# An opening in another order, with products of zeros between the first scores, and other steps for the later attention tiles

**Profiler page.** How to read it: one execution, slowest core, us unless ns; L and a number is a source line. 1 busy time by engine, 2 the same in 40 slices (tenths; PEclk the granted TensorE clock), 3 DMA queues, 4 the chain that set the end, 5 groups by cost and what they waited for, 6 DMA issues and landing times.

```text
span 665.0 us, 8714 instructions
## 1 busy us (share of the span) xinstructions
PE 644.0 (97%) x3212; PEld 524.3 (79%) x3212; DVE 381.4 (57%) x680; ACT 202.5 (30%) x500; POOL 183.8 (28%) x248
## 2 busy tenths in 40 slices
PE   3989899999999999999999999999999999999998
PEld 2679768787888888787787888888888888888886
DVE  6665787766487622567666467742266663377510
ACT  3863443532244200434433224410122210144100
POOL 4641434414221222414142421111212222211110
PEclk9979999999999999999999999999999999999999
DMA  9435162233322433341322323243322224333301
GB/s 308 143 104 202 65 204 95 55 105 103 108 85 98 148 96 132 95 130 56 91 66 79 96 96 95 96 147 97 136 95 88 71 78 144 96 96 95 96 0 64
DMA packets 29850, 70.70 MB, mean 106 GB/s; under 512 B 8176, under 2 KB 10864, under 8 KB 29808
## 3 DMA queue, kind: packets, MB, share of 16 engines
q1 hardware_dynamic: 28080, 66.99, 31.7%
q10 hardware_dynamic: 1728, 3.15, 1.3%
HBM read 66.98 MB, written 3.15 MB: 105 GB/s over the span
## 4 chain that ended last, share of the span: by engine, by line
PE 83%; issue 8%; POOL 4%; DVE 2%; ACT 2%; DMA 1%; SPq 0%; POOLq 0%; DVEq 0%
PE mlp L319 19%; PE mlp L321 18%; PE mlp L320 18%; PE scores L430 3%; PE scores L431 3%; PE scores L429 3%; POOL probs L1005 2%; PE scores L278 2%; PE turns L286 2%; PE attn_out L431 2%; PE attn_out L430 2%; PE turns L430 2%; PE turns L431 2%; PE attn_out L429 2%; PE turns L429 2%
## 5 line engine op out<-in xcount | busy, mean ns | idle before, releaser
L319 PE MATMUL mlp<-x_hi,w_hi 128*128 128x512 f32 (+1 forms) x512 | 198.0, 387 | 0.0
L1031 POOL TENSOR_SCALAR w_hi<-w_raw 128x1024 fp32r<-128x1024 f32 x108 | 116.1, 1079 | 287.9 <-PE mlp L321 200.3
L731 DVE TENSOR_TENSOR w_lo<-w_raw,w_hi 128x1024 fp32r<-128x1024 f32 x108 | 145.4, 1349 | 85.3 <-POOL w_hi L1031 85.3
L321 PE MATMUL mlp<-x_hi,w_lo 128*128 128x512 f32 (+1 forms) x512 | 192.8, 377 | 0.0
L320 PE MATMUL mlp<-x_lo,w_hi 128*128 128x512 f32 (+1 forms) x512 | 192.8, 376 | 0.0
L319 PEld LDWEIGHTS mlp<-x_hi,w_hi 128*128 128x128 f32 x512 | 96.4, 188 | 19.8 <-issue 3.6
L321 PEld LDWEIGHTS mlp<-x_hi,w_lo 128*128 128x128 f32 x512 | 96.3, 188 | 17.8
L320 PEld LDWEIGHTS mlp<-x_lo,w_hi 128*128 128x128 f32 x512 | 96.5, 188 | 16.1
L1005 POOL TENSOR_SCALAR probs<-probs,row_inv 128x184 f32<-128x184 f32 x96 | 48.7, 523 | 78.7 <-DVE row_inv L771 78.7
L832 DVE SCALAR_TENSOR_TENSOR elem<-elem,s_col 128x512 f32<-128x512 f32 x48 | 43.4, 909 | 34.6 <-ACT elem L600 34.6
L319 PE MATMUL mlp<-hid_hi,w_hi 128*128 128x512 f32 x144 | 58.3, 405 | 0.0
(11 more groups left out here) (107 smaller groups left out, 787.1 us busy)
## 6 DMA issues: line engine op xcount, KB each, us to landing
w_raw<-in_w_up SPq DMA_DIRECT2D x60, 512.0 KB, 3.5
w_raw<-in_w_down SPq DMA_DIRECT2D x24, 512.0 KB, 3.5
w_raw<-in_w_down SPq DMA_DIRECT2D x24, 384.0 KB, 2.9
kT<-in_k_t SPq DMA_DIRECT2D x8, 400.0 KB, 5.1
qT<-in_q_t SPq DMA_DIRECT2D x12, 256.0 KB, 4.5
v_all<-in_v_t SPq DMA_DIRECT2D x8, 384.0 KB, 7.3
out<-elem ACTq DMA_DIRECT2D x12, 256.0 KB, 2.1
v_a<-in_v_win SPq DMA_DIRECT2D x12, 128.0 KB, 3.5
```

Source lines behind the costliest of these rows:

```text
L319: pe.matmul(acc, wh, hi, start=first, stop=False)
L321: return pe.matmul(acc, wl, hi, start=False, stop=final)
L731: dve.tensor_tensor(w_lo[n % RING][:, :, :], w_raw[n % RING][:, :, :], w_hi[n % RING][:, :, :].bitcast(F32), ALU.subtract).then_inc(w_lo_r ...
L1031: pool.tensor_scalar(w_hi[n % RING][:, :, :], w_raw[n % RING][:, :, :], 1.0, 0.0, ALU.mult, ALU.add).then_inc(w_hi_ready, 1)
```

**Timings so far.**

- median of 3 runs: 667.43 us (664.55 to 668.86)
- the profiled execution, its own time: 666.78 us
- its span, first to last instruction: 665.0 us
- PE busy: 644.0 us, 97% of the span
- DVE, ACT, POOL busy: 381.4, 202.5, 183.8 us

**Task.**

```python
scores_l = scale * q @ k.T            # kept where |i - j| < 16
scores_s = scale * q @ k_max.T + log(32)   # k_max: maximum of each block of 32 keys
a = softmax(concat(scores_l, scores_s))
attn = a @ concat(v, v_mean)          # v_mean: mean of each block of 32 values
x = attn / rms(attn) * rms_g
h = silu(x @ w_gate) * (x @ w_val)    # 512 -> 1536
x2 = h @ w_out                        # 1536 -> 512
g = s * relu(x2 @ w_in)**2 + b        # 512 -> 2048
out = g @ w_out2                      # 2048 -> 512
```

**Modification.** What it does, part by part:

- SP issues the first queries right behind the first block of keys instead of behind the second.
- DVE begins with a memset of zeros over one row block of `x_lo1`, before its four other memsets. PE multiplies this block with itself (`keep_busy`, 128x512, 28 products into banks that are not in use): 9 before the first scores, 5, 3 and 3 between the four pairs, 2 after the last, 4 and 2 later. Nothing reads the results.
- The scores of tile 0 are made pair by pair (`first_scores`), each into banks of its own, as soon as that pair's keys are ready, instead of two pairs at a time; DVE's masks follow pair by pair.
- The hand-written order of the opening is another one on PE, ACT, DVE and POOL; `pv` takes two pairs at a time instead of one; DVE takes over half of the copies of the turned probabilities; two columns of `rstd` alternate instead of one.
- `BASES` changes: chunk 0 from 6, 22, 38, 54 to 10, 25, 40, 55, chunk 1 from 2, 19, 36, 53 to 2, 17, 32, 50; the turns of tile 4 come one step later than the table says (`turns_at`).

```diff
-    BASES = ((6, 22, 38, 54), (2, 19, 36, 53), ())
+    BASES = ((10, 25, 40, 55), (2, 17, 32, 50), ())
...
+        def first_banks(j):
+
+            return ((SC[0], SC[1]), (M[0], M[1]), (M[2], M[3]), (PT, O))[j]
...
+        def turns_at(c, s, j):
+
+            return [tau for tau in at_step(c, s, T_AT[j]) if tau > TILES] + [tau for tau in at_step(c, s, T_AT[j] + 1)
+                                                                            if tau == TILES]
...
             load_k(0, 0)
+            load_q(0)
             load_k(0, 1)
-            load_q(0)
             load_k(0, 2)
...
+            def first_scores(j):
+                if j == 0:
+                    pe.wait_ge(q_loaded[0], 16)
+                pe.wait_ge(k_win_ready, j + 1)
+                pe.wait_ge(sums_ready, j + 1)
+                for e in range(2):
+                    rows, c0 = slice(e * D, (e + 1) * D), j % 2 * SW
+                    last = pe.matmul(first_banks(j)[e][:, c0:c0 + KW], qT[0][rows, j, :], k_win[rows, j, 0:KW],
+                                     start=True, stop=True)
                 last.then_inc(scores_ready, 1)
...
+            def keep_busy(bank, n):
+
+                for _ in range(n):
+                    pe.matmul(bank[:, :], x_lo[1][:, 0, 0:P], x_lo[1][:, 0, :], start=True, stop=True)
...
-            early_scores(0, 0)
-            early_scores(0, 1)
+            pe.wait_ge(blank_done, 1)
+            keep_busy(O, 9)
+            first_scores(0)
+            keep_busy(O, 5)
+            first_scores(1)
+            keep_busy(O, 3)
+            first_scores(2)
+            keep_busy(O, 3)
+            first_scores(3)
+            pe.wait_ge(masked, NPAIR - 1)
+            keep_busy(M[3], 2)
+            early_turn(0, 0)
             early_scores(1, 0)
-            early_turn(0, 0)
+            early_turn(0, 1)
             early_scores(1, 1)
-            early_turn(0, 1)
+            early_turn(0, 2)
+            early_turn(0, 3)
+            keep_busy(O, 4)
             turn_v_sums(0)
             early_scores(2, 0)
-            early_turn(0, 2)
-            early_turn(0, 3)
-            pv(0, (0,))
-            pv(0, (1,))
-            pv(0, (2,))
-            pv(0, (3,))
+            keep_busy(O, 2)
             early_turn(1, 0)
             early_turn(1, 1)
-            pv(1, (0,))
-            pv(1, (1,))
+            pv(0, (0, 1))
+            pv(0, (2, 3))
+            early_scores(2, 1)
...
             max_k(0, 0)
             max_k(0, 1)
             dve.wait_ge(setup_done, MASKS)
             early_mask(0, 0)
             max_k(0, 2)
+            early_mask(0, 1)
             max_k(0, 3)
-            early_mask(0, 1)
-            sum_v(0, 0)
             early_mask(0, 2)
             invert_sums(0, 0)
             early_mask(0, 3)
+            sum_v(0, 0)
             sum_v(0, 1)
+            invert_sums(0, 1)
```

More of the change, by code:

```diff
@@ L98, in attention_moe_program @@
         squares, sq_half, sq_sum = sb("squares", [P, NPAIR, P]), sb("sq_half", [P, 2, P]), sb("sq_sum", [P, P])
-        mean_eps, rstd, warm = sb("mean_eps", [P, 1]), sb("rstd", [P, 1]), sb("warm", [P, 1])
+        mean_eps, rstd, warm = sb("mean_eps", [P, 1]), sb("rstd", [P, 2]), sb("warm", [P, 1])
         xn = [sb(f"xn{i}", [P, KC, P]) for i in range(2)]
@@ L357, in attention_steps @@
                 for j in range(NPAIR):
-                    for tau in at_step(c, s, T_AT[j]):
+                    for tau in turns_at(c, s, j):
                         if j == 0:
@@ L448, in early_scores @@
                 else:
-                    after(pe, masked, NPAIR * (t - 1) + 2 * g + 2)
+                    pe.wait_ge(masked, g + 1)
                     scores(t, g, (SC, M[0:2])[g])
@@ L454, in early_turn @@
                 if t < 2:
+                    if t == 0:
+                        pe.wait_ge(masked, (NPAIR, NPAIR - 1)[j % 2])
                     if j < 2:
@@ L647, in _ @@
             exp_pair(1, 0)
+            exp_pair(1, 1)
+            copy_pT(0, 2, turns[0])
+            exp_pair(1, 2)
             act.wait_ge(zeros_done, ZEROS)
@@ L755, in mask_pair @@
                 pair = NPAIR * tau + j
-                dve.wait_ge(scores_ready, pair // 2 + 1)
+                dve.wait_ge(scores_ready, j + 1 if tau == 0 else scored_until(tau) + j // 2 + 1)
                 after(dve, p_turned, pair - NPAIR + 1)
@@ L870, in attention_steps @@
                     scale_x(tau)
+            turns = (PT, M[2])
+            dve.memset(x_lo[1][:, 0, :].bitcast(F32), 0.0).then_inc(blank_done, 1)
             for at in (v_b[0][:, :, :, :], v_b[1][:, :, :, :], v_a[0][ODD_SUMS:P, 1], v_a[1][ODD_SUMS:P, 1]):
@@ L899, in _ @@
-            invert_sums(1, 0)
-            invert_sums(1, 1)
             early_mask(2, 0)
             early_mask(2, 1)
+            invert_sums(1, 1)
+            w_low(1)
+            copy_pT(1, 0, turns[0])
+            copy_pT(1, 1, turns[1])
+            invert_sums(2, 0)
+            early_mask(2, 2)
+            copy_pT(1, 3, turns[1])
+            early_mask(2, 3)
             sum_squares(0)
-            w_low(1)
+            invert_sums(2, 1)
+            copy_pT(2, 0, PT)
             add_eps(0)
-            early_mask(2, 2)
@@ L920, in _ @@
             early_mask(3, 3)
-            w_low(2)
+            sum_squares(2)
             invert_sums(3, 1)
-            sum_squares(2)
             silu(EARLY_PIECES[0])
             add_eps(2)
+            w_low(2)
+            copy_pT(3, 2, PT)
             times_value(EARLY_PIECES[0])
-            h_low(EARLY_PIECES[0])
+            w_low(3)
             scale_x(2)
             silu(EARLY_PIECES[1])
+            sum_squares(3)
+            times_value(EARLY_PIECES[1])
+            add_eps(3)
@@ L930, in _ @@
             x_low(2)
-            w_low(3)
-            times_value(EARLY_PIECES[1])
-            sum_squares(3)
-            h_low(EARLY_PIECES[1])
-            add_eps(3)
             silu(EARLY_PIECES[2])
+            h_low(EARLY_PIECES[0])
             times_value(EARLY_PIECES[2])
             scale_x(3)
-            h_low(EARLY_PIECES[2])
+            h_low(EARLY_PIECES[1])
             x_low(3)
@@ L942, in _ @@
             times_value(EARLY_PIECES[3])
+            h_low(EARLY_PIECES[2])
             h_low(EARLY_PIECES[3])
@@ L1009, in inverse_rms @@
                 pool.wait_ge(eps_added, tau + 1)
-                pool.tensor_tensor(rstd[:, :], mean_eps[:, :], minus_half[:, :], ALU.pow).then_inc(rstd_ready, 1)
+                after(pool, rstd_spread, tau - 1)
+                pool.tensor_tensor(rstd[:, tau % 2:tau % 2 + 1], mean_eps[:, :], minus_half[:, :], ALU.pow).then_inc(rstd_ready, 1)
             def used(n):
```

133 lines of the change are left out of this document (59 added, 74 removed).

**Effect.** Faster: a run takes 1.4% less time than it did.

The changed kernel takes 657.36 us (median of 4 runs, 657.1 to 657.8) where the kernel before takes 666.51 in the same set (median of 4). The ratio is 0.986, with a 95% interval of 0.983 to 0.990: 9.2 us or 1.4% less. The forecast was 659.1 us in 655.5 to 664.5.

A forecast was written before the change was run, and what follows sets the result against it. PE was taken as the bound, nearly always busy after 65 us, so gains lay in the opening and the end was counted on PE alone. Terms summed to -8.3 us: profiled 658.5, median 659.1 us, range 655.5 to 664.5.

The forecast's parts named there:

- start of PE: Opening: PE starts with zeros at about 1.4 us instead of 6.46 us, -5.1 us.
- products of zeros: Opening on PE: 28 added products, 14 at the low clock and 14 at the high, cost +8.9 us.
- values by two pairs: First four tiles on PE: fewer changes between full and half width save 0.76 us a tile, -3.0 us.
- clock: Opening on PE: zeros raise the clock early and it holds, so work done at the low clock shrinks, -7.2 us.
- idle up to 65 us: PE's idle time in the first 65 us falls from 6.4 to 4.2 us, -2.2 us.
- later steps: Tiles after the opening: new steps remove some waits and add others, +0.3 us, from -2 to +3.
- C: Rival, opening: clock rises only near 21.6 us because zeros do not raise it; 662.8 us, chance 0.08.
- E: Rival, opening: zeros do not count as work and the clock stays low until about 35 us; 671 us, chance 0.05.
- rival B: Opening: the clock rises early but falls once more, as at 35.3 us, +2.7; 661.8 us, chance 0.13.
- the likeliest case: Whole kernel: the sum as it stands, clock up early and no later fall; 659.1 us, chance 0.58.
- Rival F: Opening: new waits replace the old ones and the fills, little but the values' gain stays; 665 us, chance 0.04.
- Case D: Tiles 4, 5, 7, 9 and the stage boundary: later steps cost their full 3 us or more; 662 us, chance 0.12.

The follow-up runs named there:

- e1: The changed kernel without its 28 products of zeros: 657.77 us, ratio 0.986 to the kernel before.
- g3: The changed kernel with only the first nine of its 28 products of zeros: 657.84 us, ratio 0.986 to the kernel before.
- f2: The changed kernel with the first tile's scores waiting for key windows two pairs at a time, all products of zeros kept: 661.21 us.
- g1: The changed kernel without products of zeros and with the first tile's scores waiting for two pairs of key windows at a time: 660.56 us.
- e3: The changed kernel with the values of each pair taken by itself instead of two pairs together: 659.37 us, ratio 0.988 to the kernel before.
- e4: The kernel before with a zeroed buffer and 22 products of zeros, 14 ahead of the first scores and 8 between the two groups: 664.10 us.
- g2: The changed kernel with tile 2's last two maxima put back behind tile 0's sum of squares and mean on VectorE: 662.41 us.
- e2: The changed kernel with the old steps of tiles 4 to 11 and tile 4's third turns where they were: 658.67 us.
- f3: The kernel before with only the new steps of tiles 4 to 11 and tile 4's third turns a step later: 665.79 us.

**Why the forecast held, and where its reasons did not.**

**The sum.** -8.3 us was forecast against the profile, -9.4 of span measured. Term by term, read from the trace after:

| term | forecast | measured |
|---|---|---|
| start of PE | -5.1 | -5.0 (1.43 against 6.46) |
| products of zeros | +8.9 | +9.0 (3.65 for the first nine, some 0.28 each for the rest) |
| values by two pairs | -3.0 | -2.8 (0.35 for two pairs, eight times) |
| clock | -7.2 | -8.1 (what is left of busy time: -1.9 = 9.0 - 2.8 - 8.1) |
| idle up to 65 us | -2.2 | -2.2 (65 - 59.33 - 1.43 = 4.2) |
| later steps | +0.3 | -0.2 (7.9 against 8.1 us) |

The rest of the 9.4 is rounding and the end of the span. The clock's line is no measurement of its own, it is what the other two lines leave of PE's busy time. As a ledger of PE's time the sum is right in every line. As a story of causes it is not, and in this the forecast's hit is partly luck: terms that trade against each other were each put near their size.

**What failed: "the end can be counted on PE alone".** Four of the terms are one closed loop. Without the zeros the start gives only -1.1 (5.38 us), the products 0, the clock rises 12 us later (9.0 - 5.3 = 3.7 us more busy time), the idle time besides the start grows by 1.1: the sum is the same to 0.3, and so is the time (e1, g3). The forecast did say, in its idle term, that the other engines' chain sets the pace at the high clock, but it still had 8.9 us of products as a cost that an earlier clock had to earn back, and its rivals C and E turned on whether the zeros raise the clock. They do, and it matters little: up to 21 us PE waits for the softmax whatever its clock is (e1 and g3 have it low until 16 and from 8 to 18 us). Zeros at the low clock in the way of scores cost something (0.7 to 2.4 us, f2 against g1), but not the 3.7 and 12 us more than the forecast that the rivals C and E put on them; that far their prices, worked out on PE alone, look too high. No run has all the zeros and a clock that rises only at 21 us or later.

**The fall at 35 us (rival B).** It is gone from the trace and from the mean clock of all four executions, as the likeliest case had it, but "the last fills and denser values" are not why. e1 has no fills and no fall, e3 has the old values and no fall, e4 has the zeros and the fall, g2 has the zeros and the denser values and gets the fall back by two masks in another place. What goes with the fall is PE's waiting: between 24 and 35 us PE's longest wait is 0.27 us in the changed kernel and in e1, and 1.38 and 1.31 us in g2. The Trainium skill's rule that was weighed against it (TensorE: Matmul & The Clock Gate, Part 4: PE-mode transpose: transposes don't count as a busy PE in the same way) would have had the clock fall in the new order too. The trace doesn't agree. PE's transposes alone (products with `ident`) in the stretch from 24 to 31.8 us, in the changed kernel and in g2:

```profile
24.00:31.80 7.80, 2.82 (x16) 1.00 0.37 89
```

```profile
24.00:31.80 7.80, 1.61 (x9) 1.00 0.30 84
```

Without them PE is busy 7.07 - 2.82 = 4.25 us in the changed kernel and 5.86 - 1.61 = 4.25 us in g2. By the rule the two stretches are alike, but one ends in a fall of the clock and the other doesn't; they differ in the transposes and in the waits. A sharper pair is g3 just ahead of its fall at 8.10 us, where PE makes no transpose, and as long a stretch of the changed kernel, first as a whole and then its transposes alone:

```profile
4.70:8.10 3.40, 1.73 (x11) 0.79 (x9) 2.69 (x7) 0.65 (x3) 1.48 (x6) 1.00 1.02 359
```

```profile
28.10:31.50 3.40, 2.90 (x26) 2.35 (x25) 3.33 (x14) 2.52 (x8) 3.07 (x6) 1.00 0.38 96
```

```profile
28.10:31.50 3.40, 1.65 (x10) 1.00 0.38 96
```

With 1.73 us of other work the clock fell in g3; with only 2.90 - 1.65 = 1.25 us of it, and 1.65 us of transposes, it held in the changed kernel. These rows speak for transposes counting like other work. No run here has transposes alone.

**The idle term** was right to 0.1 us, its places in part: 0.50 at the first turn (0.3 forecast), 0.25 for the key window (0.6), 0.54 at tile 1's turn together with 1.20 for tile 2's scores (1.3 in one place), 0.55 at tile 3's second turn (0.7). The waits forecast at the next two turns (0.7) and for the root and `x1_lo_ready` (0.6) did not come, and one of 0.47 for the second window of keys (7.49 us) was not foreseen. The fourth pair was masked at 11.6 us (12.1 forecast).

**Rival F, the order gives nothing (0.04):** the opposite. The order is where the gain is: 4.2 to 5.0 us for the place of two maxima (g2), 2.8 us for the first tile pair by pair (g1 against e1), 1.4 to 2.0 for the values, about 1 for the later steps, 0 for the zeros. Each was taken out of the changed kernel alone, so they can overlap, and their sum (9 to 11) need not be 9.2. Not run by themselves are the queries' earlier place in SP's queue, the copies moved to VectorE and the second column of `rstd`.

**Later steps.** Right within a microsecond, for partly wrong reasons. Tile 7's third turn waits 1.06 us (forecast 1.2) and tile 4's 0.33 (0.7). The roots of tiles 5 and 9 hold PE for 0.29 us each where 1.1 was put down: POOL's step beside DVE's `w_lo` took 1.45 us in place of 0.55, so it was held for 0.9 us, until `w_lo` ended at 107.68, and not for the 1.8 of the forecast, which had it wait for `hid_lo` too. Not foreseen at its size was the first turn of tile 9, which waits 1.07 us for POOL's multiplications. Case D's places cost less than their gains brought; e2 and f3 make it likely that the steps gain about 1 us. One figure beside the forecast's sum was off: without the two losses of 1.1 us the sum would be 1.65 us lower, not 2.2, since the forecast took a quarter off its losses.

```profile
106.63 1.45 POOL L1045 TENSOR_TENSOR rstd<-mean_eps,minus_half 128x1 f32<-128x1 f32 x1 [7.95 <-DVE mean_eps L812]
```

**What to carry to other kernels.**

A busy engine's ledger adds up whatever the causes are, so it can forecast a time and still name the wrong edits. Before a term is called a cost or a gain, look at the waits behind it: where the engine waits for a chain of others anyway, its own products, its clock and its start all trade against that wait and the time stays. In a short pipeline over several in-order queues it pays first to look at what stands ahead of the maxima or the softmax in the queue of the engine that makes them, above all an instruction that itself waits for the engine that is to be fed; and to ask for operands one at a time where two engines would otherwise take turns.

**What the runs showed of the hardware.**

- Products of zeros count for the granted clock: with nine of them from 1.43 us on the record of 1.00 begins at 4.34 to 7.06 us in seven of the eight traces with those nine; the eighth (f2), whose nine were followed by a wait of 2.53 us, rose at 13.24. Without any it begins at 16.05 (e1) and 19.65 us (g1).
- Executions of one opening differ in when the clock rises (4.34, 6.83 and 7.06 us in the changed kernel, e2 and e3, whose first 12 us on PE are the same instructions). Tile 0 is masked 0.4 to 0.6 us later in the two that rose late, and tile 2's softmax in e2 ends no later (31.5 against 31.7 us).
- A fall of the clock came after stretches in which PE had waits of over a microsecond or several shorter ones (5.86 of 7.80 us busy in g2; 5.87 of 7.30 before; 6.05 of 7.80 in e2, ahead of 64.86 us; 1.73 of 3.40 in g3), with fewer transposes than in the changed kernel, whose clock at 7.07 of 7.80 us didn't fall.
- One POOL step takes longer beside VectorE's `w_lo`: the root took 1.45 us at 106.6 and 309.2 us and 0.55 alone (134.2 us).
